# Values right behind the scores, token mixing in two places of a unit in place of four

**Profiler page.** How to read it: one execution, slowest core, us unless ns; L and a number is a source line. 1 busy time by engine, 2 the same in 40 slices (tenths; PEclk the granted TensorE clock), 3 DMA queues, 4 the chain that set the end, 5 groups by cost and what they waited for, 6 DMA issues and landing times.

```text
span 719.5 us, 15668 instructions
## 1 busy us (share of the span) xinstructions
PE 687.2 (96%) x6604; PEld 602.0 (84%) x6604; DVE 303.6 (42%) x668; ACT 221.8 (31%) x644; POOL 171.2 (24%) x206
## 2 busy tenths in 40 slices
PE   7799999999999999999999999999979989989996
PEld 3567888889999999999999999999838757857854
DVE  3567575745346126230220221212464464464452
ACT  2455454453223020120120210211434344344342
POOL 4677565632002004000000000040050250250120
PEclk8899999989999999999999999999989999999999
DMA  7775454322122000000000000000000010010011
GB/s 217 188 227 182 126 172 128 99 58 79 41 73 75 1 0 1 1 1 1 0 1 1 1 1 1 0 30 1 1 1 1 1 45 23 1 45 23 1 67 66
DMA packets 34916, 35.62 MB, mean 50 GB/s; under 512 B 2656, under 2 KB 24352, under 8 KB 34848
## 3 DMA queue, kind: packets, MB, share of 16 engines
q1 hardware_dynamic: 34848, 34.64, 15.7%
HBM read 29.91 MB, written 4.72 MB: 48 GB/s over the span
## 4 chain that ended last, share of the span: by engine, by line
PE 89%; DVE 5%; issue 2%; DMA 1%; SPq 1%; POOL 1%; ACT 0%; DVEq 0%; ACTq 0%; POOLq 0%
PE psum L648 81%; PE psum L869 3%; PE psum L748 1%; DVE uh L1256 1%; PE psum L713 1%; PE psum L700 1%; DMA v_rows<-v 1%; PE psum L708 1%; PE psum L897 1%; DVE ucl L1118 0%; SPq L573 0%; DVE pT L1323 0%; DVE U L1185 0%; DVE xl L1118 0%; DMA out<-outs 0%
## 5 line engine op out<-in xcount | busy, mean ns | idle before, releaser
L1025 ACT ACTIVATE hh<-psum 128x384 fp32r<-128x384 f32 x72 | 35.4, 492 | 235.3 <-PE psum L648 235.3
L648 PE MATMUL psum<-uch,wc1h 128*128 128x384 f32 x288 | 96.8, 336 | 0.0
L648 PE MATMUL psum<-ucl,wc1h 128*128 128x384 f32 x288 | 96.3, 334 | 0.0
L648 PE MATMUL psum<-uch,wc1l 128*128 128x384 f32 x288 | 96.3, 334 | 0.0
L648 PE MATMUL psum<-hh,wc2h 128*128 128x384 f32 x288 | 96.2, 334 | 0.0
L648 PE MATMUL psum<-hl,wc2h 128*128 128x384 f32 x288 | 96.2, 334 | 0.0
L648 PE MATMUL psum<-hh,wc2l 128*128 128x384 f32 x288 | 96.2, 334 | 0.0
L1202 DVE SCALAR_TENSOR_TENSOR hl<-psum,hh 128x384 fp32r<-128x384 f32 x72 | 40.1, 557 | 110.2 <-ACT hh L1025 110.2
L1237 DVE TENSOR_TENSOR U<-psum,U 128x384 f32<-128x384 f32 x24 | 13.4, 557 | 108.5 <-PE psum L648 108.5
L1059 ACT ACTIVATE p_e<-psum,nmx 128x128 f32<-128x128 f32 (+4 forms) x72 | 39.0, 546 | 54.7 <-DVE nmx L1312 54.7
L648 PEld LDWEIGHTS psum<-uch,wc1h 128*128 128x128 f32 x288 | 54.1, 188 | 0.3
(11 more groups left out here) (155 smaller groups left out, 1404.6 us busy)
## 6 DMA issues: line engine op xcount, KB each, us to landing
v_win<-v SPq DMA_DIRECT2D x64, 80.0 KB
k_in<-kT SPq DMA_DIRECT2D x16, 291.0 KB, 4.7
q_in<-qT SPq DMA_DIRECT2D x16, 288.0 KB, 3.4
v_rows<-v SPq DMA_DIRECT2D x32, 144.0 KB
out<-outs SPq DMA_DIRECT2D x16, 256.0 KB, 2.0
wc1l_raw<-w_ch SPq DMA_DIRECT2D x12, 256.0 KB, 3.4
wc2l_raw<-w_ch SPq DMA_DIRECT2D x12, 256.0 KB, 4.2
wpl_raw<-w_proj SPq DMA_DIRECT2D x4, 386.0 KB, 5.4
```

The lines of the kernel that those rows point to most:

```text
L648: return pe.matmul(o, lhsT, rhs, start=first, stop=last, skip_group_check=True)
L1025: act.activation(hh[:, m, :], psum[:, bank["ch1", z, m], 0:CHUNK], ACT.Relu).then_inc(hh_done, 1)
```

**Starting point.**

| | before |
|---|---|
| time, median of 3 runs | 728.09 us (725.47 to 729.5) |
| time of the profiled execution | 721.51 us, span 719.5 us |
| PE busy, whole span | 687.2 us (96%) |
| DVE, ACT, POOL busy, whole span | 303.6, 221.8, 171.2 us |
| PE busy in 0:20, 20:40, 40:60, 60:80 us | 14.10, 17.04, 17.80, 19.08 us |
| PE busy in 80:100, 100:120, 120:140, 140:160 us | 20.00, 18.51, 20.00, 18.91 us |

**Task.**

```python
# 1. attention: a local window of 7 keys, plus attention over rows averaged in fours
q_d, k_d, v_d = mean over groups of 4 rows of q, k, v          # (B, H, 144, 64)
x = repeat(softmax(q_d @ k_d.T / 8) @ v_d, 4) + softmax(where(|i-j| < 4, q @ k.T / 8, -1e9)) @ v
x = x.transpose(0, 2, 1, 3).reshape(B, 576, 512)
# 2. mixer: tokens, then channels
xt = x.transpose(0, 2, 1)
u = x + (relu(xt @ w_tok1) @ w_tok2).transpose(0, 2, 1)         # 576 -> 256 -> 576
x = u + relu(u @ w_ch1) @ w_ch2                                 # 512 -> 1536 -> 512
# 3. four experts of causal attention (head size 64), the two best per token, weighted
logits = x @ w_gate
w = softmax over the two largest logits of a token
out = sum over the chosen e of w_e * (softmax(causal((x @ wq[e]) @ (x @ wk[e]).T / 8)) @ (x @ wv[e])) @ wo[e]
```

**Modification.** The gap between scores and values is gone, so the values of unit n-2 follow the scores of unit n at once. The two gaps behind the turns become one. A batch's mixing starts in the last gap of the step that has the batch's last values (n = 5, 9, 13), not in the first gap of the step after it, and has 8 places in place of 16; each holds two steps, the last one three. Where nothing is left to mix, a gap of the first steps holds two warming matmuls. The same steps are done in all, but for two warming matmuls that are gone.

```diff
-    mixing, slots = [], 4 * NP_
+    mixing, slots = [], 2 * NP_
 
     def gap():
         nonlocal slots
-        if n < NWARM:
-            return [("warm", 1)]
+        if not mixing:
+            return [("warm", 2)] if n < NWARM else []
         count = len(mixing) // slots
         slots -= 1
         got = mixing[:count]
@@
     for n in range(UNITS + 2):
-        if n % NP_ == 2:
-            assert not mixing
-            slots = 4 * NP_
-            if n > 2:
-                mixing = mix_steps(n // NP_ - 1)
         if n + 1 < UNITS:
             steps.append(("pool_q", n + 1))
         if n < UNITS:
             steps += [("scores", n), ("exps", n)]
             if n + NR < UNITS:
                 steps.append(("load_qk", n + NR))
-        steps += gap()
         if n >= 2:
             steps.append(("values", n - 2))
@@
         if 1 <= n <= UNITS:
             steps.append(("turns", n - 1))
-        steps += gap()
+        if n % NP_ == 1 and 1 < n < UNITS:
+            assert not mixing
+            slots, mixing = 2 * NP_, mix_steps(n // NP_ - 1)
         steps += gap()
         if n + 1 < UNITS:
             steps.append(("pool_v", n + 1))
```

**Forecast.** TensorE was taken to set the attention stage's pace from 80 us; some 15 us of new waits, less 1 us a batch of old idle time and 1 to 2 us early, left about 10 us: 738 us, 729 to 744.

**Effect.** Run time went up by 2.2%.

The changed kernel takes 744.14 us (median, 741.52 to 753.04) against 726.78 us for the kernel before in the same comparison: a ratio of 1.0225, 95% interval 1.0184 to 1.0266, so some 16 us slower (17.4 us between the medians).

What follows compares the result with a forecast made beforehand.

Steps and rivals of the forecast that it cites:

- The waits for data: TensorE in the mixing: two dependences that values or turns used to fill stand back to back, about 1.4 and 1.0 us.
- last transpose to first product: Mixing on TensorE: exposed wait of about 1.4 us, with 0.6 on ScalarE, 0.63 on VectorE and handovers.
- last first product to second product: Mixing on TensorE: exposed wait of about 1.0 us, with 0.38 on ScalarE, 0.43 on VectorE and handovers.
- The waits for banks: T2 needs a pair's first token bank back at once: about 1.4 us behind transposes, 0.75 twice a batch behind second products.
- The reason given: VectorE reads the mixing step behind the values only after the sums into U and row sum, 2.5 us after the values.
- The sum of the new waits: TensorE's new waits in the mixing: 5.3 us a batch, 4.5 for the last, some 15 us in three batches.
- old idle time: TensorE's idle time in the attention stage, 0 to 1.5 us of each 20 us: some 1 us a batch gained.
- the early steps: Slacker steps before 60 us, where the first two transposes now fall: 1 to 2 us gained.
- The strongest way to the other side: U written earlier, row sums earlier, banks free in time; only filled idle time remains: 724 us; chance of faster 0.08.

**Why the prediction was right, and where its sum was off.**

The prediction was slower, 738 us in 729 to 744, with a chance of 0.80 for slower. The kernel takes 744.14 us in place of 726.78, a ratio of 1.0225 (1.0184 to 1.0266): right in direction (whether by more than 2% the interval leaves open) and in mechanism, new waits of TensorE for data and for banks. In size 744.14 us lies at the very end of the range, and the loss of 16 to 17 us is well above the 10 forecast.

**The main cause.** TensorE sets the pace of the attention stage from its seventh unit on. The new places of the mixing steps, two in a unit and half a step earlier, put steps next to each other that had been kept apart by the scores, values and turns, so their waits for ScalarE and VectorE became TensorE's own. From the seventh unit to the channel mixer its idle time went from 3.8 to 19.1 us; 15.5 of the 19.1 us are fourteen single waits in three batches, half for data and half for PSUM banks. With only the steps regrouped so that no step follows at once the one whose result it needs, the kernel took 733.15 us (1.0113, 1.0056 to 1.017) and the idle time was 9.8 us. With VectorE's row sum also put behind the mixing, it was 7.0 us and the time 731.95 us, 1.0046 (1.0 to 1.0092) of the kernel before; this last step shows in the trace and is not clear of the noise in the time.

**The waits for data** were forecast at about 1.4 us (last transpose to first product) and 1.0 us (last first product to second product). They measured 1.53, 1.58 and 1.58 us, and 1.02 us three times. These came out right because they were built from a chain that the trace before already shows: ScalarE's copy (the high part of a value), VectorE's subtraction (the low part, what the copy left), two handovers. A kernel that only starts the mixing half a step earlier, in the old four places, has the same waits (7.9 us in three batches) and took 738.13 us: so these waits come from the neighbourhood of two steps, not from the pairing.

**The waits for banks** were forecast for T2, the pooled transposes that use a mixing step's bank next: about 1.4 us behind a pair of transposes and 0.75 us twice a batch behind second products (2.5 us less 1.6 would be 0.9; the smaller figure has no working). They measured 1.18, 1.64 and 1.87 us, and 0.55 to 0.69 us. Only two of these five short ones are T2's, 0.64 and 0.65 us. The other three belong to the last place of a batch, which holds three steps: there the third second product waits for the first one's bank (0.55, 0.55 and 0.69 us), which the prediction did not see; that its price came out near T2's is luck. The reason given, that VectorE reads the first bank of a pair only after the sums into U and the row sum, is shown for T2 by a pair of runs with the steps regrouped, in which only the row sum and what hangs on it move and TensorE's order stays: all four waits of 0.65 us go. The long waits, in these two runs in front of a third transpose, shrink from 1.93 to 1.04 us in the second batch, but only from 3.16 to 2.58 us over the three. When instead the transposes that need the bank were put last among the turns, their wait vanished and ScalarE's late copy made the next step wait (0.81 us), and the time stayed at 733.76 us: with two banks and three users in a row, moving the third user only moved the wait. The Trainium skill says in "Perfetto Trace Analysis", section "Optimization Strategy", that the same gap coming again and again on the engine that should be saturated can mean too little SBUF or PSUM for the next tile. The trace agrees in part: 7.8 us of bank waits come again from batch to batch, but T2's waits of 0.65 us went with no bank added, by the order on the reading engine. The Trainium skill, in "PSUM — Partial Sum Buffer", section "Engine vs sequencer instructions", calls the queues of ScalarE and VectorE strict first in, first out; the trace agrees with that for VectorE, as the low part at 108.45 us, for which TensorE waited, stands behind the row sum and its reciprocal, for which GpSimd waited (0.78 us).

**The terms that were mis-sized.** The sum of the new waits, some 15 us, was right (15.5). The 3 us taken off for old idle time were not: idle time rose by the full 15.3 us. Of the 3.8 us before, 1.65 us were shorter waits of the same kinds, which the longer ones took in; the rest is mostly gaps that the trace puts to no engine, and the changed kernel has 3.6 us (19.1 - 15.5) of other idle time beside the fourteen waits. The 1 to 2 us taken off for the early steps are open: the changed kernel reaches the seventh unit 1.2 us sooner in the profiled pair, with two transposes (1.04 us) already done. But three of the four experiments, with the same early order or nearly so, reach it at 55.38, 56.05 and 57.55 us against 55.16 for the kernel before, so the run-to-run spread there is as large as the gain. And the clock was no term of the sum at all. In the profiled pair TensorE is busy 2.6 us longer in the stretch, and the unchanged stages behind it, at a granted clock of 0.98 in place of 0.99 in their second half, take 3.3 us longer. So of the 6 to 7 us that the forecast of 10 us missed, 3 are old idle time that was not won. How the rest divides between the early steps and the clock these runs do not settle, as the clock differs from one execution to the next.

**The strongest way to the other side**, that VectorE's row sums would come early enough for the banks to be free, did not happen: the row sum started 1.2 us behind the end of the values (107.73 against 105.85 + 0.71 = 106.56 us), just as in the kernel before (102.60 against 101.43), and the low part of the first transpose behind that.

**What to carry to other kernels.**

When filler work is spread between the steps of a pipeline, the order among the fillers matters as much as their number: lay a step and the step that needs its result on two sides of other work, and count the users of each ring of banks between two uses of one bank. Build the price of a new neighbourhood from the chain that the trace already shows, to the reader's last instruction and with what stands ahead of it in that engine's list; here each wait that was forecast in this way came within about 0.5 us. And do not take old idle time off the price of new waits without saying what that idle time waits for: here 3 us were taken off, and idle time rose by the full 15.3 us.

**What was not expected of the hardware.**

TensorE's granted clock fell to half, the 1.2 GHz level, behind waits of one to two microseconds. Busy time of the changed kernel by 2 us; columns: window, its length, busy time of PE, PEld (TensorE's weight loads), DVE, ACT, POOL with the number of instructions, granted clock, DMA share, GB/s. TensorE had waited 1.64 us up to 109.22.

```profile
106.00:108.00 2.00, 1.58 (x16) 1.15 (x14) 1.76 (x6) 1.32 (x4) 1.75 (x3) 1.00 0.80 285
108.00:110.00 2.00, 0.78 (x7) 0.81 (x8) 1.97 (x5) 1.76 (x10) 1.39 (x2) 0.75 0.60 177
110.00:112.00 2.00, 2.00 (x13) 1.66 (x11) 0.34 (x1) 0.33 (x1) 1.38 (x2) 0.50 0.62 150
...
116.00:118.00 2.00, 2.00 (x12) 1.78 (x12) 0.00 (x0) 0.00 (x0) 0.00 (x0) 0.50 0.00 0
118.00:120.00 2.00, 2.00 (x71) 1.47 (x71) 0.67 (x3) 0.90 (x2) 0.46 (x1) 0.69 0.00 0
120.00:122.00 2.00, 1.94 (x114) 1.81 (x102) 1.60 (x3) 0.47 (x1) 2.00 (x3) 1.00 0.33 81
```

The eight pooled transposes of a unit took 1.15 us there and 0.67 us at full clock 30 us later. It stayed at half for some 9 us, in which TensorE also waited 1.58 us more. It is no simple price of a wait, though: the kernel before shows the half clock too, from 144 to 148 us with TensorE busy for the whole of it and no wait above 0.5 us in the 10 us ahead.

```profile
144.00:146.00 2.00, 2.00 (x15) 1.69 (x14) 1.97 (x5) 2.00 (x10) 1.08 (x2) 0.50 0.64 182
146.00:148.00 2.00, 2.00 (x11) 1.85 (x9) 0.05 (x1) 1.70 (x5) 1.69 (x2) 0.50 0.48 128
```

Over the stretch the clock averaged 0.96 before, 0.93 in the changed kernel, and 0.91 to 0.95 in the experiments, and did not follow their idle time (0.91 at 9.8 us, 0.95 at 12.3 us). Single runs of one kernel differ by several microseconds along with it: the kernel with the steps regrouped so that no step follows the one it needs ran in 730.02 us at a mean clock of 0.977 and in 738.44 us at 0.957. What sets off a fall was not settled by these runs.
